# Block 0 of a chunked recurrence: corner products moved behind chunk 0's first products, negated copies shared by ACT and DVE, inverse stored matrix by matrix

### Which function is being tuned?

```python
# batch 4, heads 8, seq 768, head_dim 40, all float32
for t in range(S):
    kt, vt, rt = (k[:, :, t], v[:, :, t], r[:, :, t])
    wt, at, bt = (w[:, :, t], a[:, :, t], b[:, :, t])
    y[:, :, t] = np.einsum('bhd,bhde->bhe', rt, state)
    Sa = np.einsum('bhde,bhe->bhd', state, at)
    state_decay = state * wt[:, :, None, :] - np.einsum('bhd,bhe->bhde', Sa, bt)
    state = state_decay + np.einsum('bhd,bhe->bhde', vt, kt)
...
# x = y as (3072, 320)
gate = 1.0 / (1.0 + np.exp(-(x @ w_gate)))          # (320, 1536)
x = (gate * (x @ w_val) @ w_out).astype(np.float32)
h = x @ w_in                                        # (320, 2048)
g = h * (1.0 / (1.0 + np.exp(-1.702 * h)))
out = (g @ w_out2).astype(np.float32)
```

### Which lines change?

The corner products of block 0 (`half1`, `corners`, `half2`, `join`) leave slot -1, the last before chunk 0, and stand in slot 0: on PE behind the products with v and with the state and the turning of the state, ahead of L592. On DVE, slot -1 now has the masking of `lkt` first, then `turn_halves`, then `scale_kb`; the reciprocal of chunk 5 moves to slot 0, between `corners` and `join`. In the slots before chunk 0, ACT makes the negated copies: of chunks 0 and 1 it makes two of four and DVE the other two, of chunks 2 and 3 it makes all four, behind `widen` and the copy of `wc`. `xt` is now stored as [matrix, column] in place of [column, matrix], for all blocks: the operand of L592 is contiguous, and the transpositions that write `xt` do so with a stride of 32 elements.

```diff
@@ -109,7 +109,7 @@
     pe_rs, y_done = sem("pe_rs"), sem("y_done")
     s_added, s_done = sem("s_added"), sem("s_done")
     half_turned, pe_half1, corner_out, pe_half2 = (sem(n) for n in ("half_turned", "pe_half1", "corner_out", "pe_half2"))
-    lc_out, turned, solved, xt_out = sem("lc_out"), sem("turned"), sem("solved"), sem("xt_out")
+    lc_out, lc_rest, turned, solved, xt_out = sem("lc_out"), sem("lc_rest"), sem("turned"), sem("solved"), sem("xt_out")
     x_hi, x_lo = sem("x_hi"), sem("x_lo")
     raw_gv, raw_wo = [sem(f"raw_gv{i}") for i in range(2)], [sem(f"raw_wo{i}") for i in range(2)]
     gv_hi, gv_lo, wo_hi, wo_lo = (sem(n) for n in ("gv_hi", "gv_lo", "wo_hi", "wo_lo"))
@@ -200,11 +200,6 @@
             engine.tensor_tensor(part, d[:, :, j + 1:HC, j:j + 1].to_broadcast(size), d[:, :, j:j + 1, 0:j].to_broadcast(size), ALU.mult).then_inc(step, 1)
             own(2 * j)
             engine.tensor_tensor(d[:, :, j + 1:HC, 0:j], d[:, :, j + 1:HC, 0:j], part, ALU.add).then_inc(step, 1)
-
-    def halved(c):
-
-        m = c // G + 1
-        return m if c % G == G - 1 and 0 <= m < HALVES else None
 
     def steps_of(x, i, c):
         return x[i, :, c * C:(c + 1) * C].rearrange("h t d -> t h d")
@@ -531,7 +526,7 @@
                 n, h = m * G + q // H, q % H
                 for i in range(B):
                     ins = mm(ps[b_rows(i), HALF1, q * HC:(q + 1) * HC], lkt[b_rows(i), n % LEAD, h % Z, i // 2 * J + h // Z],
-                             xt[b_rows(i), (m + 1) % 2, 0:HC, q], start=True, stop=True)
+                             xt[b_rows(i), (m + 1) % 2, q, 0:HC], start=True, stop=True)
             ins.then_inc(pe_half1, 1)
 
         def half2(m):
@@ -542,7 +537,7 @@
             for q in range(G * H):
                 for i in range(B):
                     upper = slice(b_rows(i).start, b_rows(i).start + HC)
-                    ins = mm(ps[upper, HALF2, q * HC:(q + 1) * HC], corner[b_rows(i), q], xt[b_rows(i), m % 2, HC:, q], start=True, stop=True)
+                    ins = mm(ps[upper, HALF2, q * HC:(q + 1) * HC], corner[b_rows(i), q], xt[b_rows(i), m % 2, q, HC:], start=True, stop=True)
             ins.then_inc(pe_half2, 1)
 
         pe.wait_ge(consts, 1)
@@ -584,12 +579,15 @@
                 ins.then_inc(pe_st, 1)
 
             contract(late(here(c, 0)))
+            if c == 0:
+                half1(0)
+                half2(0)
             if real(c):
                 pe.wait_ge(p_out, c + 1)
                 pe.wait_ge(xt_out, c // G + 1)
                 for h in range(H):
                     for i in range(B):
-                        ins = mm(ps[b_rows(i), X0, apart(h) * HW:apart(h) * HW + D], xt[b_rows(i), c // G % 2, :, c % G * H + h], head(p_nat[b_rows(i)], h),
+                        ins = mm(ps[b_rows(i), X0, apart(h) * HW:apart(h) * HW + D], xt[b_rows(i), c // G % 2, c % G * H + h], head(p_nat[b_rows(i)], h),
                                  start=True, stop=True)
                 ins.then_inc(pe_u, 1)
             if real(ca):
@@ -636,8 +634,6 @@
                                 ins = mm(ps[half(o), Y0 + z, col:col + C], kbt[part(z), i, j * T + 64 * o:j * T + 64 * o + 64], at[part(z), ca % LEAD, b0:b0 + C],
                                          start=True, stop=True)
                 ins.then_inc(pe_lkb, 1)
-            if c < 0:
-                half1(halved(c))
             if real(c):
 
                 pe.wait_ge(s_added, c + 1)
@@ -668,10 +664,6 @@
                         at0 = 3 * T + turned_pair(j) * B
                         ins = mm(ps[part(z), Y1, at0:at0 + B], head(winc[:, ca % WIN], 2 * j + z), pick[:].rearrange("p a b -> p (a b)"), start=True, stop=True)
                 ins.then_inc(pe_wc, 1)
-            if c >= 0:
-                half1(halved(c))
-            else:
-                half2(halved(c))
             val(here(c, 1))
             if real(c):
 
@@ -837,12 +827,12 @@
                 act.wait_ge(pe_wc, ca + 1)
                 copy(wc[:, ca % WCN], ps[0:W2, Y1, 3 * T:3 * T + B * J].rearrange("p (j i) -> p i j", j=J)).then_inc(wc_out, 1)
             result(late(here(c, 1)))
-            if real(ca) and c >= 0:
+            if real(ca):
 
                 act.wait_ge(lkb_out, ca + 1)
                 upto(act, turned, ca // G)
                 at0 = ca % G * H
-                for i in range(B):
+                for i in range(B if ca >= G else B // 2):
                     rows = b_rows(i)
                     ins = nc.scalar.activation(lc[rows, :, at0:at0 + H].rearrange("p t (j z) -> p z j t", z=Z),
                                                lkt[rows, ca % LEAD, :, i // 2 * J:(i // 2 + 1) * J], ACT.Copy, scale=-1.0)
@@ -931,6 +921,9 @@
                 dve.wait_ge(pe_spread, n + 1)
                 vec.tensor_tensor(nat_kb[:, n % KEPT], nat_kb[:, n % KEPT], ps[:, spread_bank(n):spread_bank(n) + BP, 0:HD], ALU.mult).then_inc(kb_scaled, 1)
 
+        def by_row(m):
+            return xt[:, m % 2].rearrange("p q t -> p t q")
+
         def invert_w(n):
 
             if real(n):
@@ -940,22 +933,22 @@
 
         def negate(n):
 
-            upto(dve, turned, n // G)
+            if n == 0:
+                dve.wait_ge(later_made, 1)
             dve.wait_ge(lkb_out, n + 1)
-            at0 = n % G * H
-            for i in range(B):
+            for i in range(B // 2, B):
                 rows = b_rows(i)
-                ins = vec.tensor_tensor(lc[rows, :, at0:at0 + H].rearrange("p t (j z) -> p z j t", z=Z), lkt[rows, n % LEAD, :, i // 2 * J:(i // 2 + 1) * J],
+                ins = vec.tensor_tensor(lc[rows, :, n * H:(n + 1) * H].rearrange("p t (j z) -> p z j t", z=Z), lkt[rows, n, :, i // 2 * J:(i // 2 + 1) * J],
                                         minus[rows].unsqueeze(1).unsqueeze(1).to_broadcast([C, Z, J, C]), ALU.mult)
-            ins.then_inc(lc_out, 1)
+            ins.then_inc(lc_rest, 1)
 
         def turn_halves(m):
 
             if m is not None:
                 dve.wait_ge(solved, m + 1)
                 upto(dve, pe_u, m * G)
-                vec.transpose(flat(xt[:, m % 2]), flat(ws[:, m % 2]))
-                vec.transpose(xt[:, (m + 1) % 2], ws[:, m % 2].rearrange("p t s -> p s t")).then_inc(half_turned, 1)
+                vec.transpose(by_row(m), ws[:, m % 2])
+                vec.transpose(by_row(m + 1), ws[:, m % 2].rearrange("p t s -> p s t")).then_inc(half_turned, 1)
 
         def corners(m):
 
@@ -970,7 +963,7 @@
 
             if m is not None:
                 dve.wait_ge(pe_half2, m + 1)
-                x = xt[:, m % 2, HC:, 0:G * H].rearrange("p t q -> p q t")
+                x = xt[:, m % 2, 0:G * H, HC:]
                 vec.tensor_tensor(x, x, ps[:, HALF2, 0:G * H * HC].rearrange("p (q t) -> p q t", t=HC), ALU.add).then_inc(xt_out, 1)
 
         def turn_w(n):
@@ -1012,8 +1005,12 @@
             ca = c + LEAD
             low(here(c - 1, 2))
             split(splits(c - 1, 2))
-            if c > 0:
+            if c == 0:
+                corners(0)
+            if c >= 0:
                 invert_w(ca + 1)
+            if c == 0:
+                join(0)
             if real(c):
 
                 dve.wait_ge(pe_u, c + 1)
@@ -1035,10 +1032,10 @@
             split(splits(c, 0))
             if c < 0:
                 turn_w(ca + 2)
-            scale_kb(ca + 1)
-            if c < 0:
+            if c != -1:
+                scale_kb(ca + 1)
+            if c < -1:
                 invert_w(ca + 2)
-                turn_halves(halved(c))
             if real(ca):
                 dve.wait_ge(pe_lkb, ca + 1)
                 upto(dve, lc_out, ca - LEAD + 1)
@@ -1047,14 +1044,13 @@
                 dve.wait_ge(s_added, c + 1)
                 dve.wait_ge(wc_out, c + 1)
                 vec.tensor_tensor(now, now, wc[:, c % WCN].rearrange("p i j -> p (i j)").unsqueeze(2).to_broadcast([W2, B * J, D]), ALU.mult).then_inc(s_done, 1)
+            if 0 <= ca < G:
+                negate(ca)
+            if c == -1:
+                turn_halves(0)
+                scale_kb(ca + 1)
             if c >= 0:
-                turn_halves(halved(c))
                 turn_w(ca + 2)
-            else:
-                if real(ca):
-                    negate(ca)
-                corners(halved(c))
-                join(halved(c))
             result(late(here(c, 1)))
             if real(c - 1):
                 dve.wait_ge(x_hi, c)
@@ -1067,23 +1063,21 @@
             product(here(c, 1))
             low(here(c, 1))
             split(splits(c, 1))
-            if c >= 0:
-                corners(halved(c))
             if real(c):
                 dve.wait_ge(pe_svu, c + 1)
                 vec.tensor_tensor(svu[:], scores(X0), masks, ALU.mult).then_inc(svu_out, 1)
-            if c >= 0:
-                join(halved(c))
             if real(ca) and ca % G == G - 1:
                 m = ca // G
                 dve.wait_ge(lc_out, ca + 1)
+                if m == 0:
+                    dve.wait_ge(lc_rest, G)
```

(2 more changed lines are left out.)

### What did one profiled run look like?

How to read it: one execution, slowest core, us unless ns; L and a number is a source line. 1 busy time by engine, 2 the same in 40 slices (tenths; PEclk the granted TensorE clock), 3 DMA queues, 4 the chain that set the end, 5 groups by cost and what they waited for, 6 DMA issues and landing times.

```text
span 1164.6 us, 40194 instructions
## 1 busy us (share of the span) xinstructions
PE 1083.5 (93%) x17452; PEld 902.3 (77%) x17452; DVE 577.0 (50%) x841; ACT 426.9 (37%) x722; POOL 499.6 (43%) x793
## 2 busy tenths in 40 slices
PE   3577789999999999999999999999999999999998
PEld 2466577777777777777777777777899999999997
DVE  8846557777545455546443323233444444444333
ACT  2134354554444344444432222233333333333332
POOL 3478896658476768575938100163210101010000
PEclk8568779999999999999999999999999999999999
DMA  6334436765776666666744444694201010100000
GB/s 101 57 66 78 82 76 179 212 199 146 201 185 165 165 169 180 163 175 180 188 130 140 142 154 141 221 325 162 77 1 50 1 50 0 50 0 23 0 23 23
DMA packets 207008, 136.19 MB, mean 117 GB/s; under 512 B 166016, under 2 KB 184192, under 8 KB 206848
## 3 DMA queue, kind: packets, MB, share of 16 engines
q1 hardware_dynamic: 194592, 126.33, 40.1%
q10 hardware_dynamic: 12256, 7.51, 2.5%
HBM read 107.61 MB, written 21.23 MB: 111 GB/s over the span
## 4 chain that ended last, share of the span: by engine, by line
PE 80%; DVE 6%; issue 4%; SPq 4%; ACT 2%; DMA 2%; POOL 1%; ACTq 0%; DVEq 0%; POOLq 0%
PE ps L458 6%; PE ps L447 5%; PE ps L1302 5%; PE ps L1301 5%; PE ps L1300 5%; PE ps L460 5%; PE ps L459 5%; PE ps L1320 4%; PE ps L1319 4%; PE ps L1321 4%; PE ps L504 3%; PE ps L506 2%; PE ps L505 2%; PE ps L462 2%; PE ps L461 2%
## 5 line engine op out<-in xcount | busy, mean ns | idle before, releaser
L188 POOL TENSOR_TENSOR ws<-ws,tmp 128x30 f32<-128x30 f32 (+4 forms) x330 | 196.0, 594 | 25.9
L185 POOL TENSOR_TENSOR tmp<-ws 128x30 f32<-128x30 f32 (+4 forms) x330 | 179.4, 544 | 23.8
L1137 POOL CAST x_a<-x_in 128x1536 f32 (+1 forms) x6 | 8.8, 1466 | 319.9 <-PE ps L1323 189.7
L458 PE MATMUL ps<-x_a,gv 128*128 128x512 f32 x288 | 125.4, 435 | 14.7 <-DVE pair L888 7.2
L1382 DVE TENSOR_TENSOR g<-pair,ps 128x512 f32<-128x512 f32 x96 | 66.0, 688 | 135.1 <-ACT pair L1361 135.1
L1302 PE MATMUL ps<-wo_hi,gv 128*128 128x320 f32 x384 | 118.8, 309 | 0.0
L1301 PE MATMUL ps<-wo_lo,gv 128*128 128x320 f32 x384 | 118.6, 309 | 0.0
L1300 PE MATMUL ps<-wo_hi,gv 128*128 128x320 f32 x384 | 118.3, 308 | 0.0
L460 PE MATMUL ps<-x_a,gv 128*128 128x512 f32 x288 | 113.3, 394 | 0.0
L459 PE MATMUL ps<-x_l,gv 128*128 128x512 f32 x288 | 113.2, 393 | 0.0
L1361 ACT ACTIVATE pair<-ps 128x512 f32<-128x512 f32 x96 | 57.5, 599 | 147.5 <-PE ps L1323 147.5
(11 more groups left out here) (146 smaller groups left out, 2301.8 us busy)
## 6 DMA issues: line engine op xcount, KB each, us to landing
gv<-gv_t SPq DMA_DIRECT2D x60, 768.0 KB, 5.3
wo<-wo_t SPq DMA_DIRECT2D x60, 320.0 KB, 3.1
gv_t<-gv SPq DMA_DIRECT2D x12, 768.0 KB, 4.1
winv_kb<-winv SPq DMA_DIRECT2D x120, 40.0 KB, 3.0
nat_w<-w_dram SPq DMA_DIRECT2D x96, 40.0 KB, 2.2
nat_v<-v_dram SPq DMA_DIRECT2D x192, 20.0 KB, 2.0
nat_r<-r_dram SPq DMA_DIRECT2D x192, 20.0 KB, 3.0
wo_t<-wo SPq DMA_DIRECT2D x12, 320.0 KB, 4.4
```

Source lines behind the costliest of these rows:

```text
L185: engine.tensor_tensor(tmp[:, 0:below, 0:j], ws[:, j + 1:C, j:j + 1].to_broadcast([T, below, j]), ws[:, j:j + 1, 0:j].to_broadcast([T, bel ...
L188: engine.tensor_tensor(ws[:, j + 1:C, 0:j], ws[:, j + 1:C, 0:j], tmp[:, 0:below, 0:j], ALU.add).then_inc(step, 1)
L458: mm(out, hi[:, cols], x_a[:, at0, m], start=m == 0, stop=False)
```

### How long did it take before?

| | before |
|---|---|
| time, median of 3 | 1168.54 us |
| the profiled execution: its time, its span | 1166.27 us, 1164.6 us |
| PE busy in the span | 93% |
| POOL busy in the span | 43% |
| DVE, ACT busy in the span | 50%, 37% |
| 0 to 44 us: PE busy, granted clock | 22.26 us, 0.80 |
| 44 to 60 us: PE busy, granted clock | 7.76 us, 0.50 |
| 60 to 160 us: PE busy, granted clock | 76.66 us, 0.70 to 0.76 |
| 160 to 420 us: PE busy, granted clock | 248.35 us, 0.98 |
| 420 to 700 us: PE busy, granted clock | 276.79 us, 1.00 |
| 700 to 1164 us: PE busy, granted clock | 451.66 us, 1.00 |

### What was predicted before the run?

At 44 to 65 us a serial chain through DVE and PE was taken as the bound, later PE. Some 3 us from the earlier start, about 0.5 us lost to longer turns, nothing from the contiguous operand: 1166.0 us, range 1162.0 to 1170.0.

### Did it help?

Run time went down by 0.60%.

The changed kernel takes 1163.10 us, the median of 12 runs (1159.17 to 1166.85), beside 1169.62 us for the kernel before (12 runs, 1165.99 to 1175.52). The ratio is 0.9940, with a 95% interval of 0.9923 to 0.9957: 5 to 9 us less, 6.5 us by the medians.

What follows compares the result with a forecast made beforehand.

Steps and rivals of the forecast that it cites:

- within 0.3%: Whole kernel: the case that its time stays within 0.3% of the kernel before, chance 0.57.
- the case that had been given 0.34: Whole kernel: the case that it becomes faster by over 0.3%, chance 0.34.
- The stage before chunk 0 is a serial chain, and L592 begins about 3 us earlier, at about 62 us.: At 44 to 65 us, DVE and PE in series: L592 begins at about 62 in place of 65.03 us.
- turns 1.93 and 1.91 us for 1.85 each: Before chunk 0, on DVE: two turns of the halves at 1.85 us each, both now having a strided side.
- four copies on ACT 2.55 for 2.4: Before chunk 0: four negated copies on ACT, estimated at 2.4 us from DVE's time for the same four.
- the join 0.42 for 0.6: At chunk 0, after half2 and the moved reciprocal: join takes 0.6 us, ending at 61.6 us.
- the second set of corner products: At chunk 0, on PE: half2 takes about as long as half1 (1.91 us), the reciprocal running beside it.
- The stage up to 160 us passes this on.: Up to 160 us: also a serial chain, which should pass on the start's gain of some 3 us.
- The later turns take 1.85 in place of 1.20 us, and little of it shows.: 11 later turns of ws into xt: 7 us more of DVE in all, of which about 0.5 us shows.
- Nothing from the contiguous operand, since 64 matmuls took 1.29 us with the strided one.: At L592: no gain expected from the contiguous operand; 64 matmuls took 1.29 us with the strided one.
- The strongest way to a slower kernel, 1173 us, by longer turns and ACT's copies.: Turns delay y and MLP products 0.65 us in 11 blocks, ACT's copies eat the start's gain: about 1173 us; slower, chance 0.09.

### Why was the prediction right in its range and short in its size?

The forecast was 1166.0 us, 1162.0 to 1170.0, with "within 0.3%" the likeliest. Measured were 1163.10 us, 6.5 us below the kernel before or 0.56% by the medians (0.60% by the ratio): inside the range, but in the case that had been given 0.34.

**The main cause** is two gains of similar size. The first is that the product with the inverse (L592) reads its stationary operand contiguously: 64 matmuls fall from 1.12 to 0.79 us at a granted clock of 1.00, which takes 6.0 us of PE's busy time in chunks 6 to 23 (20.22 to 14.24), where PE was busy 95% or more before the change. The second is the start: this product of chunk 0 begins at 61.79 in place of 65.03 us. The times of four kernels bear both out, each as its ratio to the kernel before in the same job: with the new layout of `xt` alone 0.9986, with the new order and the shared copies alone 0.9979, with both 0.9940. The layout takes off 1.6 us on the old order and 4.6 on the new (3.1 on average), the order and sharing 2.5 on the old layout and 5.4 on the new (3.9 on average). By the intervals of the three ratios, each average is uncertain by an estimated 2 us.

The traces agree with these averages. All are starts of the product with the inverse in us, or differences of two such starts:

| kernel | chunk 0 | chunk 5 | from chunk 6 to chunk 22 | shortest from one chunk to the next, chunks 5 to 20 |
|---|---|---|---|---|
| before | 65.03 | 169.22 | 472.23 | 29.27 |
| new layout alone | 65.83 | 172.55 | 468.89 | 28.95 |
| shared copies alone | 65.10 | 173.39 | 472.84 | 29.27 |
| order and sharing, old layout | 61.49 | 168.42 | 473.32 | 29.28 |
| the change | 61.79 | 167.59 | 470.03 | 28.94 |
| the change, later turns unstrided | 61.85 | 170.94 | 469.91 | 28.95 |
| the change, later turns twice | 61.82 | 167.53 | 475.52 | 28.99 |
| the change, all copies on DVE | 65.44 | 174.48 | 475.10 | 28.94 |

The last column is the clearest: a chunk that nothing disturbs takes 29.3 us in the three kernels with the old layout and 29.0 or 28.9 us in the five with the new one, so there the whole 0.33 us arrives. Over 16 chunks it is 472.8 us on average with the old layout and 469.6 with the new one: 3.2 us less, where 16 times 0.33 us is 5.3. Two kernels are left out of the 469.6: the one with the turns made twice, and the one with all copies on DVE, whose trace is of its slowest execution (1175.75 us), with 7.0 us of PE's waits for the weights by DMA. The kernels that start chunk 0 before 62 us reach chunk 5 at 168.6 us on average, the other three (the last row left out again) at 171.7: 3.1 us earlier, but the single traces scatter by over 3 us there. From chunk 22 to the end it is 492.4 us before and 492.5 us after, so the end of the kernel adds nothing.

Point by point:

- *The stage before chunk 0 is a serial chain, and L592 begins about 3 us earlier, at about 62 us.* Right: 61.79 us. The terms were near too: turns 1.93 and 1.91 us for 1.85 each, four copies on ACT 2.55 for 2.4, the join 0.42 for 0.6. One was right by luck in part: the second set of corner products was put at 1.9 us of work and had 1.45 us of work and 1.12 us of idle time with no wait that the profile shows.
- *The stage up to 160 us passes this on.* Right on average (3.1 us at chunk 5), but not proven by the traces, for the scatter just told.
- *The later turns take 1.85 in place of 1.20 us, and little of it shows.* Right in kind: they took 2.02 us, and with the turns put back to 1.20 us (and so with wrong places in `xt`, but the same work) the kernel had the ratio 0.9943, against 0.9940 for the change.
- *Nothing from the contiguous operand, since 64 matmuls took 1.29 us with the strided one.* This step failed. The 1.29 us was read at chunk 0, where the granted clock was 0.50, and where 64 matmuls with a contiguous operand took 1.29 us as well (L566). From chunk 5 on the clock was 0.98 to 1.00, and there the trace of before already had 1.12 us for the strided operand and 0.78 for a contiguous one. At chunk 0 the stride cost nothing even in the load: it took 164 ns at the median in both kernels (the rows below, before and after), against 147 and 108 ns over all chunks. The term was put at 0 and came to about 3 us. The range held all the same because it reached 4 us below the forecast.
- *The strongest way to a slower kernel, 1173 us, by longer turns and ACT's copies.* It did not come: neither the turns nor the copies cost what they might have. It was also summed too low: 0.65 us in each of 11 blocks on top of 1168.5 us is 1175.7 us.

The loads of the stationary operand at chunk 0, before and after (ns shortest/median/longest, first and last start):

```profile
L592 PEld LDWEIGHTS ps<-p_nat,xt x64: 127/164/165, 65.0 to 66.0; 32*32 32x32 f32 x64
L590 PEld LDWEIGHTS ps<-p_nat,xt x64: 122/164/166, 61.8 to 62.8; 32*32 32x32 f32 x64
```

The moving operand kept its size (32x40), the load became 39 ns shorter at the median over all chunks, and the 64 matmuls together took 0.33 us less. From 175 to 700 us PE's busy time on this line fell by nearly the same as that of the loads, 20.22 to 14.24 us beside 18.11 to 12.04 us.

**What stays open.** PE saved 5.3 us from chunk 6 to 22 and the chunks came 3.2 us sooner. Since undisturbed chunks gain the whole 0.33 us, the rest is lost in longer ones: from chunk 9 to 10, for one, took 33.41 us in the changed kernel and 32.03 before. What makes them longer is not shown. The longer turns are not shown to be it; waits for the next weights by DMA rose from 1.9 to 3.2 us in the changed kernel's trace but were 2.2 with the layout alone, so they are no proven cause. And whether the layout pays more on the new order than on the old (4.6 against 1.6 us) was not settled: by the intervals this difference of 3 us is uncertain by an estimated 4 us.

### What carries over to other kernels?

Read what an operand's stride costs at the clock at which most of the work runs: compare two lines of the same size there, one strided and one not (here 1.12 and 0.78 us at a granted clock of 1.00, and 1.29 us for both at 0.50), before writing down "nothing". A layout that costs the producing engine 0.8 us per block and saves the bound engine 0.33 us per chunk is a good trade only as long as the producer has slack, and this slack ends soon: with each turn made twice, 2 us more per block, the kernel took 1168.6 in place of 1163.1 us. In a serial stage, moving work away from an engine pays only if the order lets the next engine use it: with the copies shared in the old order the product with the inverse started at 65.10 us, as late as before (65.03), and with all copies on DVE ahead of the turns in the new order it started at 65.44 in place of 61.79 us.

### What did the runs show of the hardware that was not expected?

A 32x32 fp32 stationary operand read with a stride of 32 elements took 147 ns to load at the median over all chunks, 108 ns when contiguous; 64 such matmuls took 1.12 and 0.79 us at a granted clock of 1.00, and both 1.29 us at chunk 0, at a granted clock of 0.50, where both loads took 164 ns at the median. A 128x1024 turn on DVE took 1.19 to 1.25 us with both sides contiguous and 1.85 to 2.11 us with the source or the target strided; with both strided it took 1.85 to 1.91 us, so the second stride cost nothing that shows. PE's idle times with no wait behind them ("issue"), the longest of 2 to 4 us, between 60 and 165 us added up to 13.5 us in the changed kernel and to 15.8 us before, and reached 17.4 us with the shared copies alone; this scatter is more than half of the effect studied.
